# Order of the pipeline's fill and of the last head in a fused attention and MLP kernel, with the split of the first MLP weights moved behind the attention

## The chip, the cores and the metric

One core of one Trainium2 chip runs the whole kernel. The metric is device time in microseconds (us), the median of three runs; shorter is better. Its engines are TensorE (PE; PEld is its weight load), VectorE (DVE), ScalarE (ACT), GpSimd (POOL) and SyncE (SP), which issues most of the transfers.

## The reference

Three blocks follow each other, all in float32:

```
scores = (q @ k^T) / 8, masked to -1e9 where the 6 sign bits of q @ proj and k @ proj differ
attn   = exp(scores - rowmax); attn /= sum(attn) + 1e-9;  o = attn @ v      (2 x 8 heads, 768 x 64)
x      = o laid out as (2, 768, 512)
u      = x + real(fft over 512 of (fft over 768 of x))
x      = u + relu(layernorm(u) @ w_ch1) @ w_ch2                             (512 -> 2048 -> 512)
h      = gelu(x @ w_in);  u, v = halves of h;  out = x + (u * (w_sg @ (layernorm(v) * g_ln) + b_sg)) @ w_out
```

## The kernel before

Each engine has one instruction list, written out by hand, and semaphores tie the lists together. Whoever stands first in an engine's list goes first: an instruction that waits holds back everything behind it on that engine. Most float32 products are made of an upper and a lower part of fp32r type (H and L in the names): an engine rounds the data to the upper part and another subtracts it for the lower part, so an operand of TensorE is ready when both are. PS is the accumulation memory of TensorE (eight banks), and all matmuls are issued by the helper at line 846, all of ScalarE's copies by the one at line 1405.

**The attention** goes through 16 heads as a software pipeline. For one head the steps are, over four turns of the loop: transposes of queries and keys (`transposes`, "ident,qk" at line 875, target bank shared with the hash bits of the head before), upper halves on ScalarE (`upper_keys`, `upper_queries`), lower halves on VectorE (`lower_keys`, `lower_queries`, lines 1782 and 1788), hash bits (`hash_bits`, "ops,pjHL" with 108 columns), their low rows on ScalarE (`low_rows`) and bit rows on VectorE (`bit_rows`, line 1809), six passes of scores for the row maxima (`scores_for_max`, "ops", 128x384) whose maxima VectorE reduces (`maximum`, "mneg", line 1817), the row of the maxima (`max_rows`, "ident_r,mz"), six blocks of scores (`scores`, "ops", four matmuls a block), two exponentials for each block on ScalarE (`exponentials`, "E", line 1425), the sum of the exponentials on GpSimd ("esum", line 674), and the product with the values in three parts (`values`, "E,vn", or "vn,E" with 24 matmuls a part in the last heads), with a column mean of the values ahead of the first ("vsum,ones"). In the loop these steps of five neighbouring heads are interleaved; `t.head(ahead)` is the head that a step works for.

Before the loop stands the fill, `first_times` of each engine, in which the first heads get ahead. On TensorE it ends with the steps at lines 1062 to 1078. The bit rows' offsets of head 2 ("ops<-ops,bit_off", line 703) are made on GpSimd there. `keep_clock(n, bank)` issues n matmuls on "ident" that compute nothing that is used. `one_time` is one turn of the loop; the last turns are written out with the steps that no longer have a head left out, so head 15's turn holds scores and values only.

**Behind the attention** come the transforms of batch 0 (the first is "T1H,yHL" and "T1L,yHL", the second "T2H,GH" and their low parts), where ScalarE rounds to yHL, z0H and GH (`fold_hi`, `transformed_hi`) and VectorE makes the lower parts z0L (line 1910, 1908 for the rest) and GL (lines 2000 and 2002), then mirrored planes on ScalarE, then adds the residual ("X") and takes mean and variance. `reciprocal_deviation` on GpSimd makes 1/sqrt(var) (lines 765 and 767), and VectorE normalises ("un", line 2053). In the meantime batch 1's attention output is folded for its own transform ("Z<-fold", line 1981).

**The weights of the first MLP** come in pairs of 256 KB. Of pair 0 ScalarE makes the upper parts W1H and W2H (`weights_hi(0)`: 128x512 and two of 128x256; `w2_upper(0)`: 128x1024) and GpSimd the lower parts W1L and W2L (`first_weights_lower`, line 653, and `w2_lower`, line 659). All of that stands in head 14's and 15's turns, in the midst of the attention. GpSimd also adds the masked queries' values to head 14's and 15's output (`finish_head`: "fill", line 623, and "X<-X,fill", line 631) and makes the weight sums W1S (lines 643 to 648). SyncE's load of W1 pair 2 waits for all three W1L pieces, as it goes into their buffer.

Of the kernel before, what the change touches and what calls it, by code (L numbers as in the profile page):

```python
# [10 lines left out]
HEADS = B * H  # L11
# [5 lines left out]
T = S // P  # L17
# [44 lines left out]
def mixer_kernel(nc, q, k, v, proj, w_ch1, w_ch2, w_in, g_ln, w_sg, b_sg, w_out,  # L62
                 t1_hi, t1_lo, t2_hi, t2_lo, out):
    with ExitStack() as ctx:
# [141 lines left out]
        block = ctx.enter_context(nc.Block())  # L206
# [40 lines left out]
        fill = Time(-1, SLOTS)  # L247
# [14 lines left out]
        def late(t, ahead):  # L262

            return not t.looped and t.head(ahead) >= HEADS - 2

# [328 lines left out]
        def _(pool):  # L594
# [134 lines left out]
            def one_time(it, u):  # L729
                t = Time(it, u)  # L730
                if not t.looped and t.head(0) == HEADS - 2:
                    load_first_table(A["T1H"], t1_hi)
                if not t.looped and t.head(0) == HEADS - 1:
                    pool.wait_ge(rows_in, 32 * (HEADS - 1))
                    load_first_table(A["T1L"], t1_lo)
                    load_second_tables()
                if t.has(0) and not late(t, 0):
                    sum_exponentials(t, 0, 0)
                if t.has(-1):
                    fill_head(t, -1)  # L740
                if t.has(1):
                    split_lower(t, 1)
                if t.has(0) and not late(t, 0):
                    sum_exponentials(t, 0, 1)
                    sum_exponentials(t, 0, 2)
                    sum_exponentials(t, 0, 3)
                if t.has(1):
                    matches(t, 1)
                if t.has(0) and not late(t, 0):
                    sum_exponentials(t, 0, 4)  # L750
                if not t.looped and t.head(0) == HEADS - 2:
                    weight_sums(1)
                    first_weights_lower()
                    w2_lower(0)
                if t.has(-1):
                    finish_head(t, -1)
# [26 lines left out]
            for block in range(2):  # L783
                reciprocal_deviation(0, block)
# [59 lines left out]
        def _(pe):  # L844
# [110 lines left out]
            def values(t, ahead, part):  # L955
                g, s, bank = t.head(ahead), t.slot(ahead), out_bank(t, ahead)
                if part == 0:
# [9 lines left out]
                pe.wait_ge(exp_done, 2 * T * g + 4 * part + 4 + EXP_FREE)  # L967
                for kt in (2 * part, 2 * part + 1):
# [8 lines left out]
                last.then_inc(pv_step, 1)  # L977
# [48 lines left out]
            def first_times():  # L1026
# [43 lines left out]
                values(fill, 0, 0)  # L1070
                transposes(fill, 3)
                scores_for_max(fill, 2, 0)
                scores(fill, 0, 4)
                max_rows(fill, 1)
                values(fill, 0, 1)
                scores_for_max(fill, 2, 1)
                scores(fill, 0, 5)
                scores_for_max(fill, 2, 2)
                keep_clock(2, SUM_BANK)
                hash_bits(fill, 3, 0)  # L1080

            def one_time(it, u):
                t = Time(it, u)
                if t.has(0):
                    scores(t, 0, 0)
# [6 lines left out]
                if t.has(-1):  # L1092
                    values(t, -1, 2)
# [309 lines left out]
        def _(act):  # L1403
# [93 lines left out]
            def first_times():  # L1497
# [27 lines left out]
                rows_of_maximum(fill, 1)  # L1525
                exponentials(fill, 4)
                upper_queries(fill, 3)
                exponentials(fill, 5)
                low_rows(fill, 3, 0)

            def one_time(it, u):
# [31 lines left out]
                if not t.looped and t.head(0) == HEADS - 2:  # L1563
                    weights_hi(0)
# [4 lines left out]
                if not t.looped and t.head(0) == HEADS - 2:  # L1569
                    w2_upper(0)  # L1570
# [44 lines left out]
            for b in range(B):  # L1615
# [14 lines left out]
                if b + 1 < B:  # L1630
                    fold_hi(2 * b + 2)
                    fold_hi(2 * b + 3)

# [127 lines left out]
        def _(dve):  # L1761
# [102 lines left out]
            def first_times():  # L1864
# [32 lines left out]
                lower_keys(fill, 3)  # L1897
                maximum(fill, 2, 1)
                lower_queries(fill, 3)
                maximum(fill, 2, 2)  # L1900
                bit_rows(fill, 3, 0)
# [423 lines left out]
```

## Time and profile before

| | us |
|---|---|
| median of 3 runs | 719.89 |
| the runs | 719.66 to 722.77 |
| the profiled execution, its own time | 720.0 |
| its span in the profile | 718.2 |

The span is from the first to the last instruction of the profiled execution; the 1.8 us around it are the start and end of the program. In the rows below a time is in us from the start of the span. "x4" is the number of instructions in the row, "out<-in" are the program's names, and what stands in square brackets is the engine's idle time ahead of the row with the engine that ended it. In a row that groups a line's instructions the numbers behind the count are the shortest, median and longest duration in ns, with the stretch that they lie in.

### The profile page before, as it was taken

How to read it: one execution, taken by the hardware profiler on the slowest of the kernel's cores; microseconds unless marked ns; L12 is line 12 of the kernel's file. 1: busy time of each engine (PE TensorE's matmuls, PEld its weight loads, DVE VectorE, ACT ScalarE, POOL GpSimd, SP SyncE). 2: the span in 40 equal slices, each digit the busy share in tenths (PEclk: the TensorE clock that was granted, in tenths of full speed). 3: DMA queues.
4: the chain of work that ended last, by engine and by line, in shares of the span. 5: the costliest groups of instructions: out<-in, count | busy, mean ns of one | idle time of the engine just before them, and what ended most of it. 6: DMA issues, size and time to landing. Idle time of an engine off the chain costs nothing.

```text
span 718.2 us, 11703 instructions
## 1 busy us (share of the span) xinstructions
PE 707.8 (99%) x3865; PEld 585.0 (81%) x3865; DVE 470.6 (66%) x698; ACT 380.9 (53%) x707; POOL 353.9 (49%) x351
## 2 busy tenths in 40 slices
PE   8999999999999999999999999999999999999998
PEld 8766666666666899989999998999998888888886
DVE  7877787878785799876544567444435775347533
ACT  5778887888785535654445545444542553125310
POOL 4678788877887910134633262536633355015400
PEclk9999999999999999999999999999999999999999
DMA  5233232323234140031111112822003000010001
GB/s 116 55 79 84 58 77 56 82 61 73 60 84 134 40 151 2 3 112 61 60 60 59 58 59 99 251 61 60 30 2 146 1 1 0 34 55 0 1 16 72
DMA packets 71075, 45.18 MB, mean 63 GB/s; under 512 B 44996, under 2 KB 61560, under 8 KB 70520
## 3 DMA queue, kind: packets, MB, share of 16 engines
q1 hardware_dynamic: 69656, 40.99, 20.7%
q0 software_dynamic: 576, 3.43, 1.4%
q8 instruction: 26, 0.43, 0.3%
q10 hardware_dynamic: 800, 0.20, 0.1%
q14 instruction: 17, 0.14, 0.1%
HBM read 35.42 MB, written 3.15 MB: 54 GB/s over the span
## 4 chain that ended last, share of the span: by engine, by line
PE 95%; DVE 2%; ACT 1%; DMA 1%; issue 0%; SPq 0%; DVEq 0%; ACTq 0%
PE PS L846 90%; DVE mneg L1817 1%; PE PS L875 1%; PE PS L1306 1%; PE PS L1135 1%; PE PS L1352 1%; PE PS L1297 1%; PE PS L992 1%; DMA qk<-in_k_dram 1%; ACT E L1425 0%; DVE ops L1809 0%; DMA ops<-mrow 0%; DVE ops L1782 0%; DVE hL L2102 0%; SPq L526 0%
## 5 line engine op out<-in xcount | busy, mean ns | idle before, releaser
L846 PE MATMUL PS<-ops 98*128 98x384 f32 (+1 forms) x576 | 133.6, 358 | 2.7 <-ACT E L1425 1.1
L846 PEld LDWEIGHTS PS<-ops 98*128 98x128 f32 (+1 forms) x576 | 95.6, 190 | 42.7 <-ACT E L1425 20.1
L1817 DVE TENSOR_REDUCE mneg<-PS 128x1 f32<-128x768 f32 x96 | 91.4, 956 | 37.2 <-PE PS L846 36.4
L1425 ACT ACTIVATE E<-PS 128x384 f32<-128x384 f32 x192 | 83.4, 486 | 42.5 <-PE PS L846 41.8
L674 POOL TENSOR_TENSOR esum<-esum,E 128x768 f32<-128x768 f32 x56 | 102.6, 1832 | 2.8 <-ACT E L1425 0.3
L659 POOL TENSOR_TENSOR W2L<-W2R,W2H 128x1024 fp32r<-128x1024 f32 x16 | 38.8, 2428 | 107.3 <-ACT W2H L1405 107.3
L2102 DVE SCALAR_TENSOR_TENSOR hL<-pre,hH 128x384 fp32r<-128x384 f32 x42 | 46.8, 1114 | 56.2 <-ACT hH L1669 56.2
L846 PE MATMUL PS<-BH,W1H 128*128 128x384 f32 x228 | 76.8, 337 | 0.3 <-DVE hL L2102 0.2
L846 PE MATMUL PS<-BH,W1L 128*128 128x384 f32 x228 | 76.9, 337 | 0.0
L846 PE MATMUL PS<-BL,W1H 128*128 128x384 f32 x228 | 76.2, 334 | 0.0
L846 PE MATMUL PS<-W2H,hH 128*128 128x512 f32 x192 | 75.5, 393 | 0.0
L846 PE MATMUL PS<-W2H,hL 128*128 128x512 f32 x192 | 74.9, 390 | 0.0
L846 PE MATMUL PS<-W2L,hH 128*128 128x512 f32 x192 | 74.9, 390 | 0.0
L846 PE MATMUL PS<-E,vn 128*64 128x384 f32 x336 | 63.5, 499 | 0.0
L1669 ACT ACTIVATE hH<-pre 128x384 fp32r<-128x384 f32 x42 | 22.1, 526 | 58.7 <-PE PS L846 52.2
L846 PEld LDWEIGHTS PS<-BH,W1H 128*128 128x128 f32 x228 | 42.8, 188 | 3.5 <-DVE hL L2102 1.0
L846 PEld LDWEIGHTS PS<-BL,W1H 128*128 128x128 f32 x228 | 42.8, 188 | 2.3
L846 PEld LDWEIGHTS PS<-BH,W1L 128*128 128x128 f32 x228 | 42.8, 188 | 0.0
L846 PEld LDWEIGHTS PS<-W2H,hL 128*128 128x128 f32 x192 | 36.1, 188 | 7.7
L1405 ACT ACTIVATE part<-PS 128x384 f32<-128x384 f32 x56 | 27.3, 488 | 25.3 <-PE PS L846 25.3
L846 PEld LDWEIGHTS PS<-W2L,hH 128*128 128x128 f32 x192 | 36.1, 188 | 5.3
L846 PEld LDWEIGHTS PS<-W2H,hH 128*128 128x128 f32 x192 | 36.1, 188 | 5.2
(217 smaller groups left out, 1575.6 us busy)
## 6 DMA issues: line engine op xcount, KB each, us to landing
W1R<-in_moe_w_ch_dram SPq DMA_DIRECT2D x32, 256.0 KB, 3.1
W2R<-in_moe_w_ch_dram SPq DMA_DIRECT2D x32, 256.0 KB, 2.9
ops<-ops SPq DMA_DIRECT2D x30, 192.0 KB, 3.0
qk<-in_k_dram SPq DMA_DIRECT2D x32, 96.0 KB, 2.4
vn<-in_v_dram SPq DMA_DIRECT2D x32, 96.0 KB, 2.5
out_dram<-X SPq DMA_DIRECT2D x12, 256.0 KB, 2.0
qk<-in_q_dram SPq DMA_DIRECT2D x30, 96.0 KB, 2.5
WsgR<-in_moe_w_sg_dram SPq DMA_DIRECT2D x1, 2304.0 KB, 8.2
```

Source lines behind the costliest of these rows:

```text
L659: pool.tensor_tensor(M1["W2L"][:, s, :, :], M1["W2R"][:, s, :, :], rd(M1["W2H"][:, s, :, :]), ALU.subtract).then_inc(w2_lo, 1)
L674: pool.tensor_tensor(dst[:, :], first, A["E"][:, e_slot(t, ahead, kt), :], ALU.add).then_inc(esum_step, 1)
L846: return pe.matmul(dst, lhs, rhs, start=start, stop=stop, **kw)
L875: last = pe.transpose(PS[:, PREP_BANK + a, tile(c)], A["qk"][:, t.slot(ahead, 2), a * TH + c, :], ident[:, :])
L992: last = pe.transpose(PS[:, SUM_BANK, tile(c)], A["outT"][:, tile(c)], ident[:, :])
L1135: last = pe.transpose(PS[:, bank, tile(kt)], M1["un"][:, N % T, tile(kt)], ident[:, :])
L1297: last = pe.transpose(PS[:, turn_bank(n), tile(c)], R2["WsgR"][:, r, at:at + TH * (P - 1) + 1:TH], ident[:, :])
L1405: return act.activation(dst, src, ACT.Copy, scale=scale)
L1425: act.activation(A["E"][:, e_slot(t, 0, kt), half(a)], PS[:, ST_BANK + a, 0:HALF], ACT.Exp, scale=EXP_SCALE).then_inc(exp_done, 1)
L1669: act.activation(M1["hH"][:, quarter, :], src, ACT.Relu).then_inc(hhi_done, 1)
L1817: dve.tensor_reduce(A["mneg"][:, s, j:j + 1], PS[:, bank:bank + 2, 0:HALF], AX.XY, ALU.max, negate=True).then_inc(max_done, 1)
L2102: dve.scalar_tensor_tensor(M1["hL"][:, quarter, :], src, 0.0, rd(M1["hH"][:, quarter, :]), ALU.max, ALU.subtract).then_inc(hlo_done, 1)
```

## The change

It has three parts.

1. *The fill.* On TensorE head 3's transposes, head 2's first pass for the maxima and head 1's row of maxima go ahead of head 0's first values; head 3's key bits and head 0's last scores go ahead of the second values, and the two `keep_clock` matmuls behind them are gone. ScalarE makes the upper queries and low rows of head 3 each one exponential earlier, VectorE the lower queries and bit rows each one maximum earlier.
2. *The last head.* Its turn on TensorE has an order of its own, `last_head`. `values` can be issued for one key tile of the two in a part (`tiles`), and each half then waits for its own exponentials.
3. *The first MLP weights.* ScalarE's W1H and W2H of pair 0 now stand behind its last fold, ahead of batch 0's first GH; GpSimd's W1L stands behind head 15's `finish_head`, and W2L between the two reciprocal deviations.

Nothing of what is computed changes but for the two matmuls that are removed.

```diff
--- before.py
+++ after.py
@@ -263,6 +263,9 @@
 
             return not t.looped and t.head(ahead) >= HEADS - 2
 
+        def is_last(t):
+            return not t.looped and t.head(0) == HEADS - 1
+
         def out_bank(t, ahead):
             return SUM_BANK if late(t, ahead) and t.head(ahead) == HEADS - 1 else PV_BANK
 
@@ -750,8 +753,6 @@
                     sum_exponentials(t, 0, 4)
                 if not t.looped and t.head(0) == HEADS - 2:
                     weight_sums(1)
-                    first_weights_lower()
-                    w2_lower(0)
                 if t.has(-1):
                     finish_head(t, -1)
 
@@ -780,8 +781,10 @@
                     pool.tensor_tensor(M2["WinL"][:, c // 2, cols], R2["WinR"][:, c // 2, cols],
                                        rd(M2["WinH"][:, c // 2, cols]), ALU.subtract).then_inc(win_lo, 1)
 
-            for block in range(2):
-                reciprocal_deviation(0, block)
+            first_weights_lower()
+            reciprocal_deviation(0, 0)
+            w2_lower(0)
+            reciprocal_deviation(0, 1)
             for n in range(NP):
                 if n and n + 1 < NP and not plain(n + 1):
                     weight_sums(n + 1)
@@ -952,9 +955,9 @@
                     mm(dst, A["kP"][0:KFULL, s, tile(kt)], A["qP"][0:KFULL, s, half(a)], True, False)
                     mm(dst, A["kX"][:, s, tile(kt)], A["qX"][:, s, half(a)], False, True).then_inc(st_rdy, 1)
 
-            def values(t, ahead, part):
+            def values(t, ahead, part, tiles=(0, 1)):
                 g, s, bank = t.head(ahead), t.slot(ahead), out_bank(t, ahead)
-                if part == 0:
+                if part == 0 and tiles[0] == 0:
                     pe.wait_ge(v_in[s], 32 * t.turn(ahead) + 32)
                     if bank == PV_BANK:
                         pe.wait_ge(mean_done, g + MEAN_FREE)
@@ -964,8 +967,8 @@
                     if is_first(t, ahead):
                         pe.wait_ge(max_done, T + 5)
                     mm(PS[:, bank, MEAN_AT:MEAN_AT + D], ones[:, :], A["vsum"][:, s, :], True, True)
-                pe.wait_ge(exp_done, 2 * T * g + 4 * part + 4 + EXP_FREE)
-                for kt in (2 * part, 2 * part + 1):
+                pe.wait_ge(exp_done, 2 * T * g + 4 * part + 2 * tiles[-1] + 2 + EXP_FREE)
+                for kt in (2 * part + n for n in tiles):
                     if late(t, ahead):
                         for j in range(T):
                             last = mm(PS[:, bank, j * (D + 1):(j + 1) * (D + 1)], A["E"][:, e_slot(t, ahead, kt), tile(j)],
@@ -974,7 +977,22 @@
                         for a in range(2):
                             last = mm(PS[a * D:(a + 1) * D, bank, 0:HALF], A["vn"][:, s, kt, 0:D],
                                       A["E"][:, e_slot(t, ahead, kt), half(a)], kt == 0, kt == T - 1)
-                last.then_inc(pv_step, 1)
+                if tiles[-1]:
+                    last.then_inc(pv_step, 1)
+
+            def last_head(t):
+                scores(t, 0, 0)
+                scores(t, 0, 1)
+                values(t, -1, 2)
+                scores(t, 0, 2)
+                values(t, 0, 0, (0,))
+                scores(t, 0, 3)
+                values(t, 0, 0, (1,))
+                scores(t, 0, 4)
+                values(t, 0, 1, (0,))
+                scores(t, 0, 5)
+                values(t, 0, 1, (1,))
+                values(t, 0, 2)
 
             def denominators(t, ahead):
                 g = t.head(ahead)
@@ -1067,20 +1085,22 @@
                 hash_bits(fill, 2, 1)
                 scores(fill, 0, 3)
                 scores_for_max(fill, 1, 5)
-                values(fill, 0, 0)
                 transposes(fill, 3)
                 scores_for_max(fill, 2, 0)
+                max_rows(fill, 1)
+                values(fill, 0, 0)
                 scores(fill, 0, 4)
-                max_rows(fill, 1)
+                scores_for_max(fill, 2, 1)
+                hash_bits(fill, 3, 0)
+                scores(fill, 0, 5)
                 values(fill, 0, 1)
-                scores_for_max(fill, 2, 1)
-                scores(fill, 0, 5)
                 scores_for_max(fill, 2, 2)
-                keep_clock(2, SUM_BANK)
-                hash_bits(fill, 3, 0)
 
             def one_time(it, u):
                 t = Time(it, u)
+                if is_last(t):
+                    last_head(t)
+                    return
                 if t.has(0):
                     scores(t, 0, 0)
                 if t.has(2):
@@ -1089,7 +1109,7 @@
                     scores_for_max(t, 1, 3)
                 if t.has(0):
                     scores(t, 0, 1)
-                if t.has(-1):
+                if t.has(0):
                     values(t, -1, 2)
                 if t.has(1):
                     scores_for_max(t, 1, 4)
@@ -1523,10 +1543,10 @@
                 split_upper(fill, 1)
                 upper_keys(fill, 3)
                 rows_of_maximum(fill, 1)
+                upper_queries(fill, 3)
                 exponentials(fill, 4)
-                upper_queries(fill, 3)
+                low_rows(fill, 3, 0)
                 exponentials(fill, 5)
-                low_rows(fill, 3, 0)
 
             def one_time(it, u):
                 t = Time(it, u)
@@ -1560,14 +1580,10 @@
                     exponentials(t, 4)
                 if t.has(1):
                     rows_of_maximum(t, 1)
-                if not t.looped and t.head(0) == HEADS - 2:
-                    weights_hi(0)
                 if t.has(3):
                     low_rows(t, 3, 0)
                 if t.has(0):
                     exponentials(t, 5)
-                if not t.looped and t.head(0) == HEADS - 2:
-                    w2_upper(0)
                 if not t.looped and t.head(0) == HEADS:
                     fold_hi(1)
 
@@ -1630,6 +1646,8 @@
                 if b + 1 < B:
                     fold_hi(2 * b + 2)
                     fold_hi(2 * b + 3)
+                    weights_hi(0)
+                    w2_upper(0)
 
             def x_hi(b, j):
                 act.wait_ge(xt_rdy, b * T + j + 1)
@@ -1895,10 +1913,10 @@
                 maximum(fill, 1, 5)
                 maximum(fill, 2, 0)
                 lower_keys(fill, 3)
+                lower_queries(fill, 3)
                 maximum(fill, 2, 1)
-                lower_queries(fill, 3)
+                bit_rows(fill, 3, 0)
                 maximum(fill, 2, 2)
-                bit_rows(fill, 3, 0)
 
             def fold_lo(n):
 
```

**TensorE, end of the fill**, lines 1062 to 1078 ("ops" alone is a pass of scores or maxima, "ops,pjHL" hash bits, "ident,qk" transposes, "ident_r,mz" head 1's row, "E,vn" head 0's values). Before:

```order
L846 MATMUL PS<-ops 128x384 x6
L846 MATMUL PS<-vsum,ones 128x64
L846 MATMUL PS<-E,vn 64x384 x4
L875 MATMUL PS<-ident,qk 128x128 x6
L846 MATMUL PS<-ops 128x384 x6
L846 MATMUL PS<-ident_r,mz 12x128
L846 MATMUL PS<-E,vn 64x384 x4
L846 MATMUL PS<-ops 128x384 x8
L846 MATMUL PS<-ident 128x128 x2
L846 MATMUL PS<-ops,pjHL 108x384 x2
```

With the change:

```order
L849 MATMUL PS<-ops 128x384 x6
L878 MATMUL PS<-ident,qk 128x128 x6
L849 MATMUL PS<-ops 128x384 x2
L849 MATMUL PS<-ident_r,mz 12x128
L849 MATMUL PS<-vsum,ones 128x64
L849 MATMUL PS<-E,vn 64x384 x4
L849 MATMUL PS<-ops 128x384 x6
L849 MATMUL PS<-ops,pjHL 108x384 x2
L849 MATMUL PS<-ops 128x384 x4
L849 MATMUL PS<-E,vn 64x384 x4
L849 MATMUL PS<-ops 128x384 x2
```

The transposes, a maximum pass and the row go from behind the mean and four value matmuls to ahead of them; the hash bits go from the end to ahead of the second values; "ident" is gone.

**TensorE, the last head's turn** ("ops" is a block of scores, "vn,E" are value matmuls). Before:

```order
L846 MATMUL PS<-ops 128x384 x8
L846 MATMUL PS<-vn,E 128x65 x12
L846 MATMUL PS<-ops 128x384 x4
L846 MATMUL PS<-vsum,ones 128x64
L846 MATMUL PS<-vn,E 128x65 x12
L846 MATMUL PS<-ops 128x384 x8
L846 MATMUL PS<-vn,E 128x65 x12
L846 MATMUL PS<-ops 128x384 x4
L846 MATMUL PS<-vn,E 128x65 x12
```

With the change:

```order
L849 MATMUL PS<-ops 128x384 x8
L849 MATMUL PS<-vn,E 128x65 x12
L849 MATMUL PS<-ops 128x384 x4
L849 MATMUL PS<-vsum,ones 128x64
L849 MATMUL PS<-vn,E 128x65 x6
L849 MATMUL PS<-ops 128x384 x4
L849 MATMUL PS<-vn,E 128x65 x6
L849 MATMUL PS<-ops 128x384 x4
L849 MATMUL PS<-vn,E 128x65 x6
L849 MATMUL PS<-ops 128x384 x4
L849 MATMUL PS<-vn,E 128x65 x18
```

Where a whole part of 12 followed the mean and the other two came after four and eight score matmuls, groups of 6 now stand between single blocks of 4.

**GpSimd, behind the weight sums of pair 1** ("X<-X,fill" ends a head, "ve" and "rstd" are a reciprocal deviation). Before:

```order
L653 TENSOR_TENSOR W1L<-W1R,W1H 128x512
L653 TENSOR_TENSOR W1L<-W1R,W1H 128x256 x2
L659 TENSOR_TENSOR W2L<-W2R,W2H 128x1024
L631 TENSOR_TENSOR X<-X,fill 128x6x64
L723 DMA T1L<-in_t_lo_dram 128x2328
L727 DMA T2H<-in_t_hi_dram 128x1024
L727 DMA T2L<-in_t_lo_dram 128x1024
L623 TENSOR_TENSOR fill<-nomatch,vmean 128x384
L631 TENSOR_TENSOR X<-X,fill 128x6x64
L623 TENSOR_TENSOR fill<-nomatch,vmean 128x384
```

With the change:

```order
L634 TENSOR_TENSOR X<-X,fill 128x6x64
L626 TENSOR_TENSOR fill<-nomatch,vmean 128x384
L634 TENSOR_TENSOR X<-X,fill 128x6x64
L656 TENSOR_TENSOR W1L<-W1R,W1H 128x512
L656 TENSOR_TENSOR W1L<-W1R,W1H 128x256 x2
L766 TENSOR_TENSOR ve<-mv,eps 128x3
L768 TENSOR_TENSOR rstd<-ve,neg_half 128x3
L662 TENSOR_TENSOR W2L<-W2R,W2H 128x1024
L766 TENSOR_TENSOR ve<-mv,eps 128x3
L768 TENSOR_TENSOR rstd<-ve,neg_half 128x3
```

The four weight instructions that stood ahead of head 13's output (X) and of the transform's loads now stand behind the last output, head 15's, and between the two deviations (ve, rstd).

## Rows read from the trace of the kernel before

**Rows 1.** The page: busy time by engine (share of the span).

```profile
PE 707.8 (99%) x3865; PEld 585.0 (81%) x3865; DVE 470.6 (66%) x698; ACT 380.9 (53%) x707; POOL 353.9 (49%) x351
```

**Rows 2.** Windows: us; busy PE, PEld, DVE, ACT, POOL; clock; DMA share, GB/s.

```profile
28.40:40.40 12.00, 10.32 (x58) 7.12 (x57) 8.18 (x9) 7.90 (x15) 11.23 (x13) 1.00 0.31 69
230.00:260.00 30.00, 28.13 (x212) 25.53 (x211) 24.79 (x32) 14.81 (x32) 19.09 (x18) 1.00 0.34 116
```

**Rows 3.** Timeline of TensorE (start us, us, what), fill, 28.2 to 42.

```profile
28.47 0.41 PE L846 MATMUL PS<-vsum,ones 128*128 128x64 f32 x2
30.25 0.87 PE L875 MATMUL PS<-ident,qk 128*128 128x128 f32 x6
35.74 0.61 PE L846 MATMUL PS<-ident 128*128 128x128 f32 x4
38.90 0.59 PE L846 MATMUL PS<-ops,pjHL 128*108 128x384 f32 x2 [1.33 <-DVE ops L1809]
40.47 1.51 PE L846 MATMUL PS<-E,vn 128*64 128x384 f32 x8
```

**Rows 4.** Timeline of VectorE and GpSimd in the same stretch.

```profile
28.18 2.21 POOL L703 TENSOR_SCALAR ops<-ops,bit_off 12x768 fp32r<-12x768 f32 x1 [0.19 <-POOL esum L674]
28.40 0.95 DVE L1809 SCALAR_TENSOR_TENSOR ops<-PS,low_rows 12x768 fp32r<-12x768 f32 x1
```

**Rows 5.** Timeline, last head: ScalarE's W2H, then TensorE's rows.

```profile
241.24 1.06 ACT L1405 ACTIVATE W2H<-W2R 128x1024 fp32r<-128x1024 f32 x1
...
241.12 0.94 PE L846 MATMUL PS<-ops 98*128 98x384 f32 x4
242.74 1.00 PE L846 MATMUL PS<-ops 98*128 98x384 f32 x4 [0.68 <-ACT E L1425]
249.77 0.94 PE L846 MATMUL PS<-ops 98*128 98x384 f32 x4
250.95 1.01 PE L846 MATMUL PS<-ops 98*128 98x384 f32 x4 [0.23 <-ACT E L1425]
255.95 2.89 PE L846 MATMUL PS<-vn,E 128*128 128x65 f32 x24 [0.61 <-ACT E L1425]
```

**Rows 6.** Timeline at the second transform; chain of waits at the next folding.

```profile
268.15 0.15 DVE L2002 TENSOR_TENSOR GL<-PS,GH 128x2 fp32r<-128x2 f32 x1
268.44 0.36 PE L846 MATMUL PS<-T2H,GH 128*128 128x256 f32 x1
...
277.39 0.10 issue
```

**Rows 7.** Timeline and lines: VectorE and GpSimd at the same time.

```profile
234.92 0.85 POOL L687 TENSOR_SCALAR match<-mneg 128x6 f32<-128x6 f32 x1
249.69 0.98 DVE L1910 TENSOR_TENSOR z0L<-Z,z0H 128x3 fp32r<-128x3 f32 x1
249.78 0.86 POOL L623 TENSOR_TENSOR fill<-nomatch,vmean 128x384 f32<-128x384 f32 x1
...
L2053 DVE TENSOR_SCALAR un<-X,mv,rstd x12: 539/540/964, 285.8 to 407.8; 128x512 f32<-128x512 f32 x12
...
L1981 DVE TENSOR_TENSOR Z<-fold x6: 945/950/1797, 234.7 to 264.5; 128x768 f32<-128x768 f32 x6
```

**Rows 8.** Timeline from 276 and lines: what the moved work meets.

```profile
277.24 0.15 DVE L1910 TENSOR_TENSOR z0L<-Z,z0H 128x3 fp32r<-128x3 f32 x1
...
279.76 0.61 ACT L1405 ACTIVATE GH<-PS 128x2 fp32r<-128x2 f32 x2 [3.08 <-PE PS L846]
...
288.03 0.56 DVE L2000 TENSOR_TENSOR GL<-PS,GH 128x384 fp32r<-128x384 f32 x1 [0.83 <-ACT GH L1405]
...
L653 POOL TENSOR_TENSOR W1L<-W1R,W1H x3: 722/1283/2241, 240.7 to 242.6; 128x256 fp32r<-128x256 f32 x2, 128x512 fp32r<-128x512 f32 x1
...
L659 POOL TENSOR_TENSOR W2L<-W2R,W2H x16: 2364/2397/2717, 244.8 to 539.2; 128x1024 fp32r<-128x1024 f32 x16
...
303.89 0.73 POOL L643 TENSOR_TENSOR W1S<-W1R 128x256 f32<-128x256 f32 x1 [11.29 <-DVE W1L L2086]
```

## Prediction

> **What bounds the kernel now.** The page comes first: TensorE's matmul row is busy for 99% of the span, and no other engine for more than 66% [rows 1]. Time can only come from the few stretches where TensorE stands still, or goes into new ones. Busy time by windows finds them: of 12.00 us from 28.40 it is idle for 1.68, and of 30.00 from 230 for 1.87 [rows 2]; the steady loop between them has next to no idle time. The granted clock is 1.00 in both, a wait of 1.33 us included [rows 2, 3], so I price nothing by the clock. TensorE's timeline and the other engines' show what ends the waits; these follow with each part. Times are starts in us in the profile of before; I keep its clock when I say what moves.
>
> **Part 1, the fill.** Now TensorE goes through head 0's first values (mean from 28.47, next block 30.25: 1.78), the transposes of head 3, later two keep-clock matmuls (four records at 35.74, 0.61 with the tail of the last) and then waits 1.33 us at 38.90 for the bit rows of head 3 on VectorE [rows 3]. That chain is the transposes, upper and lower halves of keys and queries, hash bits, low rows, bit rows, and it starts with the transposes at 30.25. The change starts it before the values. How much sooner is set by three waits that the values cover now:
> - The transposes reuse the bank of head 2's hash bits, whose bit rows end at 28.40+0.95=29.35 [rows 4]. TensorE gets there at 28.4: a new wait of 1.1, start 29.48 instead of 30.25.
> - Head 2's first maximum needs its mask rows from GpSimd, done at 28.18+2.21=30.39 [rows 4]: start 30.5; another 0.35.
> - Head 1's row needs a split of six elements that GpSimd makes behind those mask rows; I take 0.1 more, so the row goes at about 31.0.
> From there TensorE runs on: values 31.15 to 32.95, scores 4 to 33.65, head 2's second maximum to 34.0, hash bits of head 3 (the query copy no longer stands behind an exponential, so the low halves end near 33.9) to 34.35, scores 5 to 35.05, values to 36.5, third maximum to 36.85, scores of head 1 to 37.6, key bits 37.6 to 37.95. Their other input, the moved halves, is issued 1 us earlier too. VectorE's third maximum of head 2 ends at 38.1 and gates the next at 38.15; in the profile the values after that pair begin at 40.47 [rows 3], now about 39.4. **Part 1: -1.05.** Bounds: 0 if the new waits eat it all; -1.2 by all that could go on this stretch (1.68 of idle time [rows 2] and 0.6 of keepers, 2.3) less the first new wait alone. The value sums, GpSimd's order and SyncE's order do not change; GpSimd idles before head 1's first sum, so it is no later.
>
> **Part 2, the last head.** Three waits on the exponential end at 242.74 (0.68), 250.95 (0.23, and 0.16 of it behind the array's pipeline) and 255.95 (0.61, likewise) [rows 5].
> - The copy W2H of 1.06 us stands ahead of head 15's first exponential [rows 5]. Where nothing stands there a score block follows the one before it after 1.18 (249.77, 250.95) [rows 5], so the second starts at 241.12+1.18=242.30: -0.44.
> - Half a values part (12 of the 24 records that last 2.89 with the tail of the last [rows 5], some 1.3 to the next block) now stands between score blocks. A lone block is followed after 1.18, by when its first exponential is through; block and half part last 0.8+1.3=2.1. Both waits go: -0.39 and -0.77. Mean and part two keep their places; two more changes of operand cost 0.05 together.
> Sum -1.55: the transforms start at 257.1, not 258.65. **Is that late enough for their input?** The second transform needs three low parts from VectorE, ready at 268.30 against TensorE's start at 268.44, and at 277.39 the next batch's folding ends as TensorE comes to need it [rows 6]. VectorE has no slack, so it must be as much earlier. It gains 0.44 with the end of head 14's values. And in z0L (0.98, where 0.15 is usual) and a feature fold (1.80, where 0.95 is usual) it waits for GpSimd [rows 7, 8]; with the weight splits gone GpSimd runs its loads and head 14's fill 2.5 to 4 us earlier, and these end before the feature fold. By hand that is 1.6 earlier at head 15's mean. **Part 2: -1.55**; at least -0.44, at most -1.6.
>
> **Part 3, the weights behind the attention.** What leaves is costless where it stood but for W2H above: GpSimd is off the chain there. ScalarE takes the three W1H copies and W2H (1.06 and some 1.3) after its last fold, in 3.08 of idle time before 279.76 [rows 5, 8]: hidden by 0.7. SyncE's load of pair 2 waits for the last W1L split, so it can't go out before some 280; GpSimd reads it at 303.89 [rows 8], over 20 later: hidden. GpSimd had nothing to do there, but VectorE had. What happens when both work on SBUF is in the trace: `match`, six elements wide, took 0.85 beside a fold of VectorE; z0L ended with GpSimd's fill; normalising has a median of 0.54 and, beside a weight sum, 0.96 [rows 7]. One waits for the other's whole instruction. Now:
> - W1H's first copy ends near 277.20, so GpSimd starts W1L (1.28 [rows 8]) near 277.27. z0L, for which TensorE waits, starts at 277.24 [rows 8]. In the row at 249.69 z0L started 0.09 before GpSimd's fill and still ran after it [rows 7]. By that row z0L ends at 277.3+1.28=278.6: **TensorE 1.17 later**.
> - The two short W1L pieces (0.72 each) come between VectorE's next two low halves: 0.7 more for VectorE.
> - W2L (2.36) follows the first deviations, and meets the first normalisations, which stand in VectorE's queue ahead of the last low part of the transform: held 2.1. VectorE idled 0.83 there [rows 8] and ScalarE's mirrored planes were 1.5 early, so of 2.86 late in all some 1.4 reach TensorE, the 1.17 in them.
> **Part 3: +1.45**, +1.05 if z0L goes first (then the planes and hL are late instead). Bounds: 0 (GpSimd always gets in beside work that reads PSUM), and +3.65, W1L's first piece and W2L both in full on the path.
>
> The Trainium skill, SBUF — State Buffer, section SBUF: two separate sides, says that the pair of ports which VectorE and GpSimd share goes to the instruction that starts first, for its whole length, if VectorE's has two SBUF inputs. By that rule z0L would go first, and the sum would be 0.4 lower; the row at 249.69 speaks against it.
>
> **Sum.** -1.05 -1.55 +1.45 = -1.15. The profiled execution took 720.0 (span 718.2); the median shown is 719.89, 0.1 below it. So 718.85 against that execution, and **718.7** as a median.
>
> **Rivals.**
> 1. *Sharing costs nothing*: W1L falls beside VectorE's four residual adds, which read PSUM. For: they fill most of the time there. Against: two low halves of SBUF data stand between them. -2.6: **717.3**. Chance 0.2.
> 2. *VectorE's chain limits part 2.* If its SBUF work does not shrink, TensorE gains 1.1 less before it meets the second transform. For: GpSimd still adds head 14's fill there. **719.8**. Chance 0.15.
> 3. *The fill gives nothing*: the three new waits eat it. For: they are sure; against: the wait at 38.90 is longer and the keepers go. **719.8**. Chance 0.12.
> 4. *Slower: W2L on the path.* The last low part of the second transform stands behind three normalisations; if all 2.36 of W2L and W1L's 1.28 come through, part 3 costs 3.65. It decides from 2.6 on. Alone **720.9**; with part 2 cut as in rival 2, 722.0. Against: VectorE's 0.83 of idle time and ScalarE's 1.5. Chance 0.1.
> 5. *The change does not do what it says*: keep the clock. The keepers removed are two and TensorE's new wait is 1.1, shorter than one that it has now. Chance 0.03, +1 or more.
> The forecast has the other 0.4.
>
> **How the numbers follow.** All cases lie between 717.3 and 722.0. The range for 8 in 10 reaches from 717.0 (rival 1 with a fuller part 1) to 720.6, leaving out most of rivals 4 and 5. A measurement of this kernel tells 0.5%, 3.6 us, from no change; below 716.3 or above 723.5 lies almost nothing: runs before reached 722.77 once. Faster 0.02, same 0.95, slower 0.03.
>
> **What would show it.** Part 1: no keepers near 35, a wait of about 1.1 before head 3's transposes, none of 1.33 at the key bits, steady loop 1 us earlier. Part 2: no wait over 0.2 on E between 241 and 257, first transform some 2.6 before its old time. Part 3: z0L or a low half of 1.4 or more beside W1L, normalising of 2 us or more beside W2L, and a TensorE wait on z0L or the mirrored planes near 275 to 292. I am wrong if the loop starts no earlier, if the transforms wait for VectorE before 268, or if VectorE's rows beside W1L keep their lengths.

## The result

| | before | with the change |
|---|---|---|
| median of 12 runs, us | 719.81 | 717.94 |
| lowest and highest, us | 719.58, 722.77 | 717.58, 720.0 |
| the profiled execution, us (its span) | 720.0 (718.2) | 717.7 (715.8) |

The ratio to before is 0.9978, with a 95% interval of 0.9968 to 0.9988: 1.9 us less in the median, inside the forecast range and 0.8 below the forecast 718.7. The 12 times stand in two groups, seven from 717.58 to 717.99 and five from 719.49 to 720.0. The five have a mean granted clock of 0.997 or 0.998 in their records, the seven of 0.999 or 1.000; what that is, the experiments show.

**The profile after.** Busy time by windows, the two stretches of [rows 2], same columns:

```profile
28.40:40.40 12.00, 11.14 (x61) 7.09 (x61) 8.93 (x10) 8.40 (x18) 11.17 (x13) 1.00 0.38 85
230.00:260.00 30.00, 29.52 (x234) 27.88 (x235) 24.97 (x39) 12.86 (x29) 17.32 (x16) 1.00 0.31 111
```

TensorE is idle for 0.86 of the 12.00 us instead of 1.68, and for 0.48 of the 30.00 instead of 1.87. Its timeline shows where (start us, us, engine, line, what; in brackets the idle time before and what ended it); the first five rows are the fill, the next two the last head, the last two the second transform and its mirrored planes:

```profile
29.05 0.87 PE L878 MATMUL PS<-ident,qk 128*128 128x128 f32 x6 [0.91 <-DVE ops L1827]
30.13 0.60 PE L849 MATMUL PS<-ops 76*128 76x384 f32 x2 [0.20 <-POOL ops L706]
30.62 0.23 PE L849 MATMUL PS<-ident_r,mz 128*12 128x128 f32 x1
30.83 0.41 PE L849 MATMUL PS<-vsum,ones 128*128 128x64 f32 x2
33.77 0.57 PE L849 MATMUL PS<-ops,pjHL 128*108 128x384 f32 x2
...
240.02 0.95 PE L849 MATMUL PS<-ops 98*128 98x384 f32 x4
241.18 1.00 PE L849 MATMUL PS<-ops 98*128 98x384 f32 x4 [0.22 <-ACT E L1445]
...
265.44 0.30 PE L849 MATMUL PS<-T2H,GH 128*128 128x256 f32 x1
...
290.25 0.39 PE L849 MATMUL PS<-T2H,MH 128*128 128x256 f32 x1 [0.24 <-ACT ML L1425]
```

In the fill the wait of 1.33 at the key bits and the two "ident" matmuls [rows 3] are gone, and two new waits stand in their place, 0.91 and 0.20. In the last head only 0.22 is left of the three waits of [rows 5]; those of 0.23 and 0.61 are gone. The second transform starts at 265.44 instead of 268.44 [rows 6]. Then something is given back, which the rows of VectorE and GpSimd show:

```profile
274.18 0.15 DVE L1928 TENSOR_TENSOR z0L<-Z,z0H 128x3 fp32r<-128x3 f32 x1
274.85 2.27 DVE L1926 TENSOR_TENSOR yHL<-Y,yHL 128x1536 fp32r<-128x1536 f32 x1
277.05 0.70 DVE L1928 TENSOR_TENSOR z0L<-fold,z0H 128x3 fp32r<-128x3 f32 x1
283.76 3.27 DVE L2071 TENSOR_SCALAR un<-X,mv,rstd 128x512 f32<-128x512 f32 x3
...
274.22 4.21 POOL L656 TENSOR_TENSOR W1L<-W1R,W1H 128x512 fp32r<-128x512 f32 x3 [14.25 <-ACT W1H L1425]
282.29 0.19 POOL L766 TENSOR_TENSOR ve<-mv,eps 128x3 f32<-128x3 f32 x1 [3.86 <-DVE mv L2064]
283.44 2.39 POOL L662 TENSOR_TENSOR W2L<-W2R,W2H 128x1024 fp32r<-128x1024 f32 x1
```

The three W1L pieces took 4.21 beside VectorE's lower parts, and W2L stood across the first of three normalisations. Without it three take 1.45 (from 285.75 in the trace of before, 0.54 each [rows 7]); here 3.27.

From the starts of the same blocks in both traces, the change of each stretch:

| up to | before | after | difference | added in the stretch |
|---|---|---|---|---|
| scores ahead of every step that the change moves | 25.75 | 25.40 | -0.35 | start of the program -0.35 |
| mean of head 14's values, steady loop | 231.82 | 230.71 | -1.11 | fill -0.76 |
| first transform | 258.65 | 255.74 | -2.91 | last head -1.80 |
| second transform | 268.44 | 265.44 | -3.00 | -0.09 |
| first transposes of un | 289.36 | 286.29 | -3.07 | -0.07 |
| first product of the MLP | 298.26 | 295.79 | -2.47 | **+0.60** |
| end of the span | 718.2 | 715.8 | -2.4 | |

The first row of the table stands on these lines, before and with the change:

```profile
25.75 1.35 PE L846 MATMUL PS<-ops 98*128 98x384 f32 x6 [0.22 <-ACT E L1425]
...
25.40 1.34 PE L849 MATMUL PS<-ops 98*128 98x384 f32 x6 [0.19 <-ACT E L1445]
```

Nothing that the change moves stands ahead of them, so the 0.35 is not its doing: this row moves from run to run (from 25.28 to 27.23 in the traces here). Without it the two traces differ by 2.05. Undisturbed runs of the kernel before have spans of 717.7 to 718.9.

### The profile page after: what moved, and what is told of

It is laid out like the page before. It is cut to its first block, busy times and chain, and to the rows that moved or that the text cites. A ratio compares the mean times of both kernels' runs of the same rounds, so it can differ in the third digit from the quotient of the medians.

```text
span 715.8 us, 11695 instructions
## 1 busy us (share of the span) xinstructions
PE 706.9 (99%) x3861; PEld 583.8 (82%) x3861; DVE 471.9 (66%) x698; ACT 381.1 (53%) x707; POOL 356.8 (50%) x351
## 4 chain that ended last, share of the span: by engine, by line
PE 92%; DVE 5%; ACT 1%; DMA 1%; POOL 1%; issue 0%; SPq 0%; DVEq 0%; ACTq 0%; POOLq 0%
PE PS L849 87%; PE PS L878 1%; DVE mneg L1835 1%; PE PS L1372 1%; PE PS L1326 1%; PE PS L1010 1%; PE PS L1317 1%; PE PS L1155 1%; DVE yHL L1926 1%; DVE X L2034 1%; DMA qk<-in_k_dram 1%; DVE un L2071 0%; DVE st L2059 0%; POOL ops L706 0%; DVE ops L1827 0%
```

## Experiments

The ratios are to runs of the kernel before on the same chip; the spans are those of all runs of a kernel, with the mean clock in brackets where it is 0.998 or lower. "Undisturbed" runs are those with a mean clock of 0.999 or 1.000.

### One part alone

The first three apply one part of the change's diff to the kernel before; the fourth applies parts 1 and 2, without the weights. The code is cut ("..."): what is left out is that part's other lines in the change's diff.

**Part 1 alone (e1)**

```diff
-                values(fill, 0, 0)
                 transposes(fill, 3)
                 scores_for_max(fill, 2, 0)
+                max_rows(fill, 1)
+                values(fill, 0, 0)
...
-                keep_clock(2, SUM_BANK)
-                hash_bits(fill, 3, 0)
...
```

> The kernel before with part 1 (the fill) alone. Theory: the fill's 1.1 us are kept to the end, because nothing in the steady loop depends on absolute time, and they don't need the other parts: span 717.1 (-1.1), the last head's waits on E as before (0.7, 0.2, 0.6), transforms start at 257.55. Rival (the last head's side engines, transfers and VectorE have no slack, so that a fill that is 1.1 earlier is given back at a transfer or at the transforms): span 717.6 to 718.2.

Spans 717.0, 717.0, 717.1, 717.2, 717.4, 717.5 and then 718.9, 719.0, 719.3, 719.5 (0.997 to 0.998) and 720.4 (0.995); median 719.31, ratio 0.9998 (0.9985 to 1.001). Six runs have the gain to the end, though less of it than the 1.1 of the theory: some 0.8 off the 717.8 to 718.0 of before, which agrees with the 0.76 above. Five do not, and the profiled execution was one of them. TensorE's timeline and two of the one-microsecond windows of it:

```profile
29.91 0.87 PE L875 MATMUL PS<-ident,qk 128*128 128x128 f32 x6 [0.90 <-DVE ops L1808]
30.99 0.59 PE L846 MATMUL PS<-ops 76*128 76x384 f32 x2 [0.21 <-POOL ops L703]
31.70 0.48 PE L846 MATMUL PS<-vsum,ones 128*128 128x64 f32 x2
32.11 2.83 PE L846 MATMUL PS<-E,vn 128*64 128x384 f32 x8
...
29.00:30.00 1.00, 0.10 (x2) 0.09 (x2) 0.97 (x2) 0.80 (x3) 1.00 (x1) 1.00 0.00 0
33.00:34.00 1.00, 1.00 (x6) 0.28 (x4) 0.97 (x2) 0.00 (x0) 1.00 (x5) 0.50 0.01 3
```

The granted clock is 1.00 in the wait and up to 31, 0.50 (1.2 of 2.4 GHz) from 32 to 35, and 1.00 again from 36. Eight value matmuls take 2.83 instead of 1.51. The fall begins 4 us ahead of the place where the two removed `keep_clock` matmuls stood (35.74 [rows 3]), so it is not their absence. From the scores at 26.25 to the mean of head 14's values it takes 206.89 here and 205.31 in the changed kernel: 1.6 of the 1.9 us by which these runs are longer. Where the rest is was not found. It answers the expectation in a way that neither theory had: the fill's gain is kept to the end, but the new wait is followed by half the clock in some runs and by the full one in others.

**Part 2 alone (e2)**

```diff
+                if is_last(t):
+                    last_head(t)
+                    return
...
```

> The kernel before with part 2 (the last head alternates) alone; W2H stays ahead of head 15's first exponential. Theory: the two waits of 0.23 and 0.61 and what the array's pipeline loses at them go (-1.3), the wait of 0.68 stays, transforms start at 257.3. Then VectorE decides: it is level with TensorE at the second transform (268.30 against 268.44) and has not lost its meetings with GpSimd, so TensorE waits there for GL: between -0.3 and -0.6 at the end, span 717.7. Rival (VectorE gains by itself as TensorE does, since it waits for TensorE): the full -1.3, span 716.9.

Spans 717.5 to 719.0, median 719.88, ratio 0.9996 (0.9987 to 1.0005). The lowest is 0.3 below before's lowest. The wait that the theory names is there, and longer than thought:

```profile
243.90 1.01 PE L849 MATMUL PS<-ops 98*128 98x384 f32 x4 [0.67 <-ACT E L1446]
269.30 0.36 PE L849 MATMUL PS<-T2H,GH 128*128 128x256 f32 x1 [1.01 <-DVE GL L2023]
```

**Part 3 alone (e3)**

```diff
-                    first_weights_lower()
-                    w2_lower(0)
...
-            for block in range(2):
-                reciprocal_deviation(0, block)
+            first_weights_lower()
+            reciprocal_deviation(0, 0)
+            w2_lower(0)
+            reciprocal_deviation(0, 1)
...
```

> The kernel before with part 3 (the weights behind the attention) alone. Theory: W2H gone from the last head gives -0.45, W2L beside the first normalisation costs 0.6 (un of 2.3 us; the mirrored planes late, a wait of 0.24 and slower starts around it), W1L costs nothing as z0L starts 0.04 ahead of it: span 718.3, no difference. Rival (W1L first, by chance of some 0.03 us, since three engines start together at z0L): z0L of 1.4, another 1.2 at group 4 of the first transform: span 719.5.

Spans 718.1 to 719.1, median 720.39, ratio 1.0008 (0.9999 to 1.0017). W2H away from the last head turns the wait of 0.68 into one of 0.23, and 0.6 is lost behind the un transposes (first product at 298.27 against 298.26 before, though these transposes came at 288.78 instead of 289.36). By itself this part is worth nothing.

**Parts 1 and 2, weights as before (e4)**

```diff
+                    first_weights_lower()
+                    w2_lower(0)
...
-                    weights_hi(0)
-                    w2_upper(0)
...
```

(against the changed kernel)

> The changed kernel with part 3 undone (W1H, W2H, W1L, W2L back in the attention). Theory: loses the 0.45 at head 15's second block of scores, gains the 0.6 behind the transforms, unless VectorE limits at the second transform as it still meets GpSimd's splits: span 715.7 if it does not, about 716.4 if it does. A wait of TensorE on GL near 265.9 would show the latter.

Spans 716.8, 716.8, 716.9, 716.9, 716.9, 717.1 and 718.6 to 719.1 five times (0.997); median 718.96. Undisturbed it is 1.0 longer than the changed kernel's 715.6 to 716.0. TensorE's row at the second transform and VectorE's between heads 14 and 15:

```profile
268.90 0.35 PE L849 MATMUL PS<-T2H,GH 128*128 128x256 f32 x1 [1.01 <-DVE GL L2022]
...
248.41 2.13 DVE L1928 TENSOR_TENSOR yHL<-Y,yHL 128x1536 fp32r<-128x1536 f32 x1
250.47 0.98 DVE L1930 TENSOR_TENSOR z0L<-Z,z0H 128x3 fp32r<-128x3 f32 x1
251.59 2.67 DVE L2001 TENSOR_TENSOR Z<-fold 128x768 f32<-128x768 f32 x2
```

With the change the two folds at this place take 1.83 together, here 2.67, and yHL 1.82 there against 2.13. From the mean (vmean, 247.17 here and 244.85 there) to the end of GL, VectorE needs 21.59 against 20.40. So the two parts need each other. From the mean of head 14's values to the second transform the kernel before takes 36.62 (231.82 to 268.44), part 2 alone 36.32 (232.98 to 269.30), part 3 alone 36.24 (231.63 to 267.87), and the change 34.73: 0.30 and 0.38 apart, 1.89 together.

The profiled execution is one of those with a lower clock, and shows the same fall as that of e1, with the same value matmuls of 2.83:

```profile
31.58 2.83 PE L849 MATMUL PS<-E,vn 128*64 128x384 f32 x8
...
32.00:33.00 1.00, 1.00 (x6) 0.32 (x4) 0.97 (x2) 0.33 (x1) 1.00 (x3) 0.50 0.00 1
```

**How much of the weights (e12).** The changed kernel with the W1 splits back in head 14's turn, W2H and W2L left behind the attention:

```diff
                     weight_sums(1)
+                    first_weights_lower()
...
-            first_weights_lower()
             reciprocal_deviation(0, 0)
             w2_lower(0)
...
+                if not t.looped and t.head(0) == HEADS - 2:
+                    weights_hi(0)
...
-                    weights_hi(0)
                     w2_upper(0)
```

> The changed kernel with the W1H and W1L splits back in head 14's turn; only W2H and W2L stand behind. Theory: in the run with all four back (e4) VectorE's fold and lower part met GpSimd's head outputs and TensorE stood 1.01 at GL. With only W1L (2.7) ahead of GpSimd's outputs half of that comes back: a wait on GL of 0.3 to 0.6, undisturbed spans 716.1 to 716.3. Rival (W2L's 2.4 alone pushed the outputs into VectorE's folds): no wait on GL, 715.7 as with the change. Rival (any delay of GpSimd does it): a wait of 1.0, 716.7. The clock falls in some runs as in the changed kernel.

Nine spans from 715.6 to 715.9 and two of 717.6 and 717.8 (0.997, 0.998); ratio 0.9972 (0.9964 to 0.9981), no longer than the changed kernel. The wait on GL is there, at the size expected:

```profile
265.84 0.35 PE L849 MATMUL PS<-T2H,GH 128*128 128x256 f32 x1 [0.44 <-DVE GL L2021]
274.63 0.16 DVE L1929 TENSOR_TENSOR z0L<-Z,z0H 128x3 fp32r<-128x3 f32 x1
275.30 1.75 DVE L1927 TENSOR_TENSOR yHL<-Y,yHL 128x1536 fp32r<-128x1536 f32 x1
276.97 0.16 DVE L1929 TENSOR_TENSOR z0L<-fold,z0H 128x3 fp32r<-128x3 f32 x1
283.14 3.28 DVE L2072 TENSOR_SCALAR un<-X,mv,rstd 128x512 f32<-128x512 f32 x3
```

But the end is not later. The three normalisations again take 3.28, yet TensorE doesn't wait for the mirrored planes: from the first transposes of un to the first product it needs 8.90 (286.75 to 295.65), as in the kernel before, and the changed kernel 9.50. VectorE reaches the normalisations earlier, as no W1L piece stands beside its lower parts: they take 1.75 and 0.16, against 2.27 and 0.70 in the changed kernel. So W2L by itself costs TensorE nothing; the 0.60 needs both.

### W2L ahead of the deviations (e5)

```diff
             first_weights_lower()
-            reciprocal_deviation(0, 0)
             w2_lower(0)
+            reciprocal_deviation(0, 0)
             reciprocal_deviation(0, 1)
```

> The changed kernel with W2L right behind W1L, ahead of both reciprocal deviations. Theory: GpSimd stands idle for 3.86 there, VectorE then works on PSUM (residual adds, GL) and on one SBUF operand (statistics), and neither waits for GpSimd; the first normalisation is 0.54 again instead of 2.35, GL and the mirrored planes 1.3 earlier, TensorE's wait of 0.24 goes: 0.6 less than the changed kernel, spans of its undisturbed runs 715.1 to 715.2 instead of 715.8. Rival (the transfer of the cost: W2L of 2.4 still running at the statistics makes them long, or is itself held until the deviations are late): 715.5 to 715.8. The clock falls in the fill in as many runs as in the changed kernel.

Spans 715.1, 715.1, 715.1, 715.5, 715.7, and six of 716.9 to 717.5 (0.998); median 718.71. GpSimd's and VectorE's rows:

```profile
278.36 2.41 POOL L662 TENSOR_TENSOR W2L<-W2R,W2H 128x1024 fp32r<-128x1024 f32 x1
282.25 0.19 POOL L766 TENSOR_TENSOR ve<-mv,eps 128x3 f32<-128x3 f32 x1 [1.49 <-DVE mv L2064]
...
277.63 1.88 DVE L2034 TENSOR_TENSOR X<-PS,X 128x512 f32<-128x512 f32 x3
279.96 1.87 DVE L2059 BATCH_NORM_STATS2 st<-X 128x6 f32<-128x512 f32 x3
283.72 1.46 DVE L2071 TENSOR_SCALAR un<-X,mv,rstd 128x512 f32<-128x512 f32 x3
```

The same W2L of 2.4 beside residual adds that read PSUM and beside statistics lengthens none of them (0.68 for one of either, as without it), and the normalisations are back at 1.46. The first product comes at 295.16 instead of 295.79, and 8.90 behind the first transposes of un (286.26), as before. That is the 0.6, shown by taking W2L away from the normalisation. The W1L pieces still make VectorE's lower parts longer here (2.28 and 0.70), so by themselves they cost TensorE nothing either.

### The new wait in the fill

**Half of head 0's values in the wait (e6)**

```diff
                 scores_for_max(fill, 1, 5)
+                values(fill, 0, 0, (0,))
                 transposes(fill, 3)
                 scores_for_max(fill, 2, 0)
                 max_rows(fill, 1)
-                values(fill, 0, 0)
+                values(fill, 0, 0, (1,))
```

> The changed kernel with the mean and the first half of head 0's values ahead of head 3's transposes, where TensorE now waits 0.91. Theory on time: head 3's chain keeps its times, 1.1 of TensorE's work is done in the wait: steady loop and end 0.9 earlier, span 714.9. Theory on the clock: the runs of 719.5 (5 of 12) have a fall to half the clock for some 3 us right behind this wait; with the wait filled they are gone: none or one of 11 runs over 1.5 above the lowest. Rival on time (a wait behind it takes over: mean or values wait for VectorE's sixth maximum, or head 3's bit rows end the slack in front of the second maxima): span 715.4 to 715.8. Rival on the clock (it falls for another reason): again 4 to 6 of 11 runs high.

Six runs, spans 715.8 to 717.6, all at a clock of 0.999 or 1.000; median 718.0. On time the theory fell and its rival held: from the scores that start at 26.18 to the first transform it takes 230.30, and in the changed kernel run again from 25.28 as much, 230.30. TensorE has nothing to wait for at the transposes, and stands at the hash bits instead:

```profile
34.54 0.60 PE L849 MATMUL PS<-ops,pjHL 128*108 128x384 f32 x2 [0.84 <-DVE ops L1807]
```

The wait of 0.91 costs no time by its length. The chain of head 3 begins with bit rows of head 2 on VectorE and sets the pace, whatever TensorE does in between.

**Both edits together (e8)**

> Both of these edits together. Theory: they meet in different places and add up: span 714.3, median 716.1, no runs of a lower clock. Rival: VectorE's chain in the last head or at the second transform takes part of the second gain: span 714.6 to 714.9.

Spans 715.0, 715.1, 715.2, 715.3 and 717.0 (no lower clock; in this one, which was profiled, the scores that start at 25.28 in the changed kernel start at 27.23, so the whole program began later); median 716.99, ratio 0.9956 (0.9943 to 0.997). The 714.3 was not reached, as the half values give no time; what they give is that none of the five runs is at a lower clock.

**The changed kernel again (e9)**, on the same chip:

> The changed kernel again, on the same chip as its variants: undisturbed spans 715.7 to 716.1; theory (the wait of 0.91 puts the clock at risk): 3 to 7 of 11 runs 1.9 higher with a mean clock of 0.997 or 0.998. Rival (the high runs belong to one chip and not to the kernel): none or one.

Six spans from 715.6 to 716.0, clock 0.999 or 1.000: no run with a fall, where 5 of 12 had one before. So the fall is not the kernel's alone; e5, which has the same fill, had it in 6 of 11 runs on this chip.

**A longer wait (e11)**

```diff
                 scores_for_max(fill, 1, 5)
+                pe.wait_ge(max_done, 2 * T)
                 transposes(fill, 3)
```

> The changed kernel with a longer wait: head 3's transposes also wait for head 1's last maximum on VectorE, so 1.9 instead of 0.91. Theory (the clock falls because of this wait, in some runs): the share of runs with a mean clock of 0.998 or less rises to 9 of 11 or more, median 720 to 721; undisturbed runs 716.6 to 716.8 (some of the 0.96 is hidden behind VectorE). Rival (the fall does not depend on the wait): 3 to 6 of 11 runs, median 718.6 to 719.2.

Spans 716.3, 716.3, 716.4, 716.4 and eight from 717.6 to 719.1 (0.995 to 0.997); median 719.62. The wait is 1.89 long. 8 of 12 runs fall, between the two expectations. Its profiled execution has the wait and no fall. Over all kernels here: with a wait of 0.91 at this place 23 of 62 runs are at a mean clock of 0.998 or less (5 of 12, 5 of 11, 5 of 11, 6 of 11, 0 of 6, 2 of 11), with 1.89 8 of 12, and with the wait filled (half values, both edits, and the next kernel) none of 16. The filled kernels have five or six runs each; the first six runs of each of the six kernels with the 0.91 hold 14 falls in 36. That the wait brings the fall rests on these counts; that a longer one brings it more often is not shown by them.

**Scores ahead of the hash bits (e10)**, besides both edits

```diff
                 scores_for_max(fill, 2, 1)
-                hash_bits(fill, 3, 0)
                 scores(fill, 0, 5)
+                hash_bits(fill, 3, 0)
...
                 exponentials(fill, 4)
-                low_rows(fill, 3, 0)
                 exponentials(fill, 5)
+                low_rows(fill, 3, 0)
```

> Both edits and, in the fill, head 0's last scores ahead of head 3's hash bits on TensorE (and its exponentials ahead of head 3's low rows on ScalarE). With half the values in the first wait TensorE stood for 0.84 at the hash bits instead. Theory: that wait is VectorE's and ScalarE's chain from the transposes, and TensorE has a block of scores (0.8) that doesn't need it; of 0.84 some 0.35 stay, as the block needs the bank of the scores before it: 0.5 less than with both edits, undisturbed spans 714.5 to 714.8, median 716.4. Rival (VectorE's maxima bound the fill; the wait moves on to the second maxima of head 2 or of head 1): 715.0 to 715.3 as with both edits. No wait of 0.9, so no run with a lower clock.

Five runs, spans 714.3 to 714.6, median **716.24**, ratio **0.995** (0.9937 to 0.9962): the best version here, 3.7 below the kernel before. The window of the fill and TensorE's row at the hash bits:

```profile
28.40:45.00 16.60, 16.60 (x90) 10.45 (x90) 12.53 (x15) 13.56 (x26) 13.93 (x16) 1.00 0.28 62
33.87 0.61 PE L849 MATMUL PS<-ops,pjHL 128*108 128x384 f32 x2
```

TensorE has no idle time at all from 28.40 to 45. The theory that it had a block to do which doesn't need the chain was right: 0.7 less than with both edits alone, where 0.5 was expected.

## Why the prediction came out as it did

The time was in the range, in the right direction, and its sum was too cautious: -1.15 against -2.4 between the profiled executions (-2.05 from the same row on) and -1.9 in the medians. By its steps:

- **Part 1, -1.05: right in kind, 0.3 too large.** Measured -0.76 from the same row on; the other 0.35 of the -1.11 is the start of the program. The transposes started 0.91 late for the bit rows where 1.1 was said, the maximum pass 0.20 for the mask rows where 0.35 was said, and the row with no wait. The sum priced TensorE's work behind them too short: 2.10 from the end of the first values to the start of the second (32.95 to 35.05), measured 2.36 (32.61 to 34.97), with a block of scores at 0.70 where it takes 0.78. VectorE's third maximum, which gates the next pass, comes as much later. Steady loop and keepers came out as described.
- **Part 2, -1.55: right in kind, a little small.** Measured -1.80. Up to the mean of head 15's values it is 0.43 less (0.44 said). Behind it the score blocks take 1.19 less (1.16 said), and the 72 value matmuls 7.76 instead of 7.95; the prediction added 0.05 there for changes of operand, a term that no run shows. That this needs VectorE to be as much earlier, and that the freed GpSimd gives it, was the step most at risk, and e2, e4 and e12 bear it out: with all weights back TensorE waits 1.01 for GL, with the W1 splits back 0.44. Rival 2 is what parts 1 and 2 would do without part 3.
- **Part 3, +1.45: the price was wrong.** Measured +0.60 (+1.05 was said for the case that z0L goes first). The step that failed is z0L: the prediction let GpSimd's W1L in ahead of it by the row at 249.69 [rows 7], and put TensorE 1.17 later. In the trace z0L starts at 274.18, 0.04 ahead of W1L, and takes 0.15; TensorE is not late. This is no accident of one execution: in all eight traces in which W1L stands there, z0L starts 0.04 or 0.05 ahead of it and takes 0.15 or 0.16. The Trainium skill, SBUF — State Buffer, section SBUF: two separate sides, gives the shared ports to the instruction that starts first, for its whole length, and for this pair the trace agrees (0.15, beside a W1L of 1.30). The traces don't settle more: at 249.69 z0L started 0.09 ahead and still took 0.98, and what sets these two apart is open. The rest of the price was near. VectorE's next low parts lost 1.07 beside the W1L pieces (0.7 said) and the normalisation 1.81 beside W2L (2.1 said). Less the 0.83 and 1.5 of slack that the prediction names, that is 0.55, and 0.60 was measured. The same working with the prediction's own terms, 1.17, 0.7 and 2.1, gives 1.64; its 2.86 and 1.4 don't come out of the terms it shows. Neither loss costs anything alone: e5 has only W1L's and e12 only W2L's, and both need the 8.90 of before.
- **Rival 5, 0.03: wrong.** It was argued that a wait of 1.1 is shorter than one that TensorE had already, and that one left the clock at 1.00. The length alone does not decide: with the 0.91, 23 of 62 runs are at a lower mean clock, and in the two of these that were profiled (e1, e4) the clock falls some 2 us behind the wait's end. It cost 1.9 where it fell, and "+1 or more" was the right size. The median of the change hides it only because seven of twelve runs were spared; e5, 0.6 faster undisturbed, has a median 0.8 higher.

## What to carry to other kernels

Price a part of a change together with the engine that its gain would meet next: here the last head's order and the moved weights gained 0.30 and 0.38 up to the second transform, and 1.89 together. Work on SBUF that moves to an idle GpSimd belongs beside VectorE's PSUM reads and statistics, not beside its SBUF copies. And a new wait of TensorE is worth filling with real work even where its length costs nothing, as this one in the fill was: a single profile didn't show in how many runs the clock fell behind it.

## What was not expected of the hardware

- The clock fell to half behind a wait of 0.91 for some 3 us (0.50 in the windows from 32 to 35 in e1, from 32 to 34 in e4). These two are profiled; by the mean clock it was 23 of 62 runs, and 8 of 12 behind a wait of 1.89. The kernel before has a wait of 1.33 some 10 us later; 5 of its 85 runs here were 2.9 longer, three of them with a recorded clock of 0.995, and no profile of one was taken, so where the clock fell in those is open. So is why the same kernel had falls in 5 of 12 runs at one time and in none of 6 at another.
- Beside W1L's first piece VectorE's long split of SBUF data (yHL) took 2.27 instead of 1.75; the W1L piece that came up meanwhile took 2.26 instead of 0.72 and ended 0.6 behind yHL; and z0L, next on VectorE, took 0.70 instead of 0.15 and ended with it. Each stood behind the other engine's instruction in turn.
- The same GpSimd instruction of 2.4 cost VectorE 1.8 beside a normalisation and nothing beside residual adds from PSUM and statistics.
